# Middle stage of a three-stage kernel: the up product of fourteen token tiles in pairs, as seven Strassen block products

**Profiler page.** How to read it: one execution, slowest core, us unless ns; L and a number is a source line. 1 busy time by engine, 2 the same in 40 slices (tenths; PEclk the granted TensorE clock), 3 DMA queues, 4 the chain that set the end, 5 groups by cost and what they waited for, 6 DMA issues and landing times.

```text
span 600.1 us, 11053 instructions
## 1 busy us (share of the span) xinstructions
PE 579.2 (97%) x3555; PEld 475.8 (79%) x3556; DVE 314.8 (52%) x746; ACT 226.3 (38%) x709; POOL 152.6 (25%) x170
## 2 busy tenths in 40 slices
PE   5999999999999999999999999998999999999995
PEld 4777777768888788888888878987989974499894
DVE  5999999875666666665666623258212011130210
ACT  3788888743323333434343322212122221121120
POOL 5666666650101111234222300110000111101001
PEclk9999999999999999999999999999999999999999
DMA  9667777300000071000000000000960116300000
GB/s 178 155 165 171 176 173 192 80 21 19 17 17 36 17 276 41 18 23 29 17 17 17 35 2 18 33 35 1 368 244 17 49 36 215 128 8 34 15 17 35
DMA packets 68876, 47.22 MB, mean 79 GB/s; under 512 B 54744, under 2 KB 56760, under 8 KB 68848
## 3 DMA queue, kind: packets, MB, share of 16 engines
q1 hardware_dynamic: 64560, 40.49, 23.3%
q0 software_dynamic: 1920, 5.77, 2.6%
q10 hardware_dynamic: 2368, 0.59, 0.6%
HBM read 37.40 MB, written 9.96 MB: 79 GB/s over the span
## 4 chain that ended last, share of the span: by engine, by line
PE 91%; DVE 5%; issue 1%; DMA 1%; ACT 0%; POOL 0%; ACTq 0%; DVEq 0%; POOLq 0%
PE pair L1010 17%; PE bank L610 16%; PE pair L610 16%; PE bank L1025 16%; PE pair L743 5%; PE pair L771 3%; PE pair L1118 3%; PE pair L727 3%; PE pair L1711 2%; PE pair L1689 2%; PE pair L741 2%; PE bank L754 2%; PE bank L1138 1%; DVE arena L868 1%; DVE work L898 1%
## 5 line engine op out<-in xcount | busy, mean ns | idle before, releaser
L1010 PE MATMUL pair<-x_hi,lead_hi 128*128 128x256 f32 x288 | 82.1, 285 | 0.0
L1010 PE MATMUL pair<-x_lo,lead_hi 128*128 128x256 f32 x288 | 81.6, 283 | 0.0
L1010 PE MATMUL pair<-x_hi,lead_lo 128*128 128x256 f32 x288 | 81.6, 283 | 0.0
L1588 POOL TENSOR_TENSOR rstd<-ln_small 128x1 f32 (+1 forms) x18 | 25.4, 1411 | 169.3 <-DVE ln_small L678 169.3
L1081 POOL DMA_INDIRECT out<-work,lead_sidx x18 | 17.9, 992 | 187.6 <-ACT work L1065 156.4
L610 PE MATMUL pair<-w_hi,x_hi 128*128 128x512 f32 x144 | 58.7, 407 | 0.1
L610 PE MATMUL pair<-w_hi,x_lo 128*128 128x512 f32 x144 | 56.5, 393 | 0.0
L610 PE MATMUL bank<-w_hi,lnT_hi 128*128 128x512 f32 x144 | 56.3, 391 | 0.0
L1010 PEld LDWEIGHTS pair<-x_hi,lead_hi 128*128 128x128 f32 x288 | 55.3, 192 | 1.3 <-issue 0.8
L610 PE MATMUL pair<-w_lo,x_hi 128*128 128x512 f32 x144 | 56.2, 390 | 0.0
L610 PE MATMUL bank<-w_lo,lnT_hi 128*128 128x512 f32 x144 | 56.1, 390 | 0.0
(11 more groups left out here) (239 smaller groups left out, 1211.7 us busy)
## 6 DMA issues: line engine op xcount, KB each, us to landing
entry<-in_moe_w SPq DMA_DIRECT2D x12, 1024.0 KB, 9.9
arena<-in_q SPq DMA_DIRECT2D x32, 144.0 KB, 2.8
x_dram<-work SPq DMA_DIRECT2D x18, 256.0 KB, 2.0
arena<-in_moe_w SPq DMA_DIRECT2D x8, 512.0 KB, 7.7
arena<-in_k SPq DMA_DIRECT2D x28, 144.0 KB, 3.1
arena<-in_v SPq DMA_DIRECT2D x16, 144.0 KB, 2.2
work<-in_v SPq DMA_DIRECT2D x16, 135.0 KB
arena<-in_moe_w_in SPq DMA_DIRECT2D x8, 256.0 KB, 3.2
```

What stands on the lines that cost most here:

```text
L1010: ins = pe.matmul(lead_h_ps[n % 2][:, jj * BLK:(jj + 1) * BLK], a[:, w], b[:, x], start=(passes == 1), stop=(passes == 3 * KC))
L1588: pool.tensor_tensor(rstd[:, bass.ds(t, 1)], var_eps, minus_half, ALU.pow).then_inc(rstd_ready, 1)
```

**Old kernel.**

- time, median of 3 runs: 602.17 us (602.11 to 602.99)
- span of the profiled execution: 600.1 us
- TensorE busy: 579.2 us (97% of the span)
- VectorE busy: 314.8 us (52%)
- ScalarE busy: 226.3 us (38%)
- GpSimd busy: 152.6 us (25%)
- granted TensorE clock: 9 tenths or more of full speed in every one of 40 slices
- chain that ended last: TensorE 91%, VectorE 5%, issue 1%, DMA 1%
- up and down product (one source line) on that chain: 16% + 16% of the span
- GpSimd's low part of a lead weight, 128x1024 (7 timed): mean 2372 ns
- ScalarE's high part of a lead weight, 128x1024 (8 timed): mean 1036 ns

**Computes.**

```
x = attention(q, k, v)                  # 4 x 8 heads, 576 tokens, 64 wide; half local, half strided mask
x = x.transpose(0, 2, 1, 3).reshape(2304, 512)
# middle stage
h = x @ w_in                            # 512 -> 1024   (the up product)
e = exp(h - max(h)); solu = h * e / (sum(e) + 1e-9)
ln = (solu - mean) / sqrt(var + 1e-6) * g_ln
x2 = ln @ w_out                         # 1024 -> 512   (the down product)
# last stage: one of 8 experts per token
logits = x2 @ w_gate + modality_bias[modality_id]
e_idx = argmax(logits); gate = softmax(logits)[e_idx]
out[token] = gate * (relu(x2 @ w1[e_idx]) @ w2[e_idx])
```

**Patch.** Tiles 0 to 3 keep the up product of before. Tiles 4 to 17 are taken as seven pairs. For a pair, the 256 x 512 block of tokens times the 512 x 1024 weight is cut in two along each dimension, which gives eight products of a 128 x 256 block with a 256 x 512 block. They are replaced by seven products of sums (Strassen's scheme in Winograd's form), six matmuls of 128x512 each. The sums of weight blocks (`t1` to `t4`) are made once on GpSimd, ahead of the pairs, and stored in high and low parts where the lead expert's weights go later. The sums of token blocks (`s1` to `s4`) are made for each pair on GpSimd and split by ScalarE and GpSimd. Intermediate sums are accumulated in PSUM, with copies taken in between by ScalarE (`keep`) and three additions by VectorE (`add_up`); `h` of both tiles of a pair then lies in SBUF, except that of the plain tiles. The order of TensorE's work is laid out anew for a pair, and the loops over slots are unrolled. The lead expert's weights are split behind the last pair: the first half is loaded during the pairs, the second half after the last pair's products, into space that the up weights leave.

```diff
-        lead_raw = arena[:, 0:2 * KC * F]
+        lead_raw = arena[:, 0:KC * F]
+        lead_raw2 = entry0[:, 0:KC * F]
+
+        HK = KC // 2
+        TB = HK * HALF
+        t_raw = arena[:, KC * F:2 * KC * F]
+        h_late, p5_kept = t_raw[:, 0:FF], t_raw[:, FF:FF + HALF]
+        s_raw = t_raw[:, FF + HALF:FF + HALF + 2 * DM]
 
         bank = [ctx.enter_context(nc.psum_tensor(f"bank{i}", [P, HALF], F32)) for i in range(2)]
         pair2 = ctx.enter_context(nc.psum_tensor("pair2", [P, 2 * HALF], F32))
...
                     (NI, 0): [(1, 0, 2)], (NI, 1): [(1, 0, 3)], (NI, 2): [(1, 1, 0)]}
 
+        FIRST_PAIR = 2
+        PLAIN = 2 * FIRST_PAIR
+        LAST_PAIR = NT // 2 - 1
+        PAIRS = LAST_PAIR + 1 - FIRST_PAIR
...
+            sp.wait_ge(t_made, 4)
             sp.wait_ge(lead_chosen, 1)
             e = sp.value_load(lead_id[0:1, 0:1], min_val=0, max_val=E - 1)
             rows1 = w1.rearrange("e (c p) f -> e c p f", p=P)[bass.ds(e, 1)]
             rows2 = w2.rearrange("e (c p) d -> e c p d", p=P)[bass.ds(e, 1)]
             for n in range(4):
                 sp.dma_start(lead_raw[:, n * F:(n + 1) * F], rows1[:, n].rearrange("o p f -> (o p) f")).then_inc(lead_in, 16)
+            with sp.Fori(STORED, NT - 3) as t:
+                store(t)
+            sp.wait_ge(prod_ready, product(LAST_PAIR, PRODUCTS))
             for n in range(4):
-                sp.dma_start(lead_raw[:, (4 + n) * F:(5 + n) * F].rearrange("p (c d) -> p c d", c=2),
+                sp.dma_start(lead_raw2[:, n * F:(n + 1) * F].rearrange("p (c d) -> p c d", c=2),
                              rows2[:, 2 * n:2 * n + 2].rearrange("o c p d -> (o p) c d")).then_inc(lead_in, 16)
-            with sp.Fori(SNAP + 2, NT) as t:
...
+            def x_block(name):
+
+                kept = {"a11": (x_hi, x_lo, 0), "a12": (x_hi, x_lo, DM // 2), "a22": (x_hi, x_lo, DM)}
+                sums = {"s1": (0, 0), "s2": (0, DM // 2), "s4": (1, 0), "s3": (1, DM // 2)}
+                if name in kept:
+                    hi, lo, first = kept[name]
+                    return [(hi[:, first + c * P:first + (c + 1) * P], lo[:, first + c * P:first + (c + 1) * P])
+                            for c in range(HK)]
+                chunk, first = sums[name]
+                cols = [slice(HALF + first + c * P, HALF + first + (c + 1) * P) for c in range(HK)]
+                return [(wi_hi[:, chunk, x], wi_lo[:, chunk, x]) for x in cols]
+
+            def w_block(name):
+
+                kept = {"b11": (0, 0), "b21": (HK, 0), "b22": (HK, HALF)}
+                if name in kept:
+                    chunk, first = kept[name]
+                    return [(wi_hi[:, chunk + c, first:first + HALF], wi_lo[:, chunk + c, first:first + HALF])
+                            for c in range(HK)]
+                at_ = ("t1", "t3", "t2", "t4").index(name) * TB
+                return [(lead_hi[:, at_ + c * HALF:at_ + (c + 1) * HALF],
+                         lead_hi[:, 4 * TB + at_ + c * HALF:4 * TB + at_ + (c + 1) * HALF]) for c in range(HK)]
+
+            X_PS, W_PS, Y_PS = pair0[:, 0:HALF], pair0[:, HALF:2 * HALF], pair2[:, 0:HALF]
+
+            def multiply(ps, x_name, w_name, first):
+
+                three_passes(pe, ps, slice(0, HALF), x_block(x_name), w_block(w_name), first, True,
+                             more=not first).then_inc(prod_ready, 1)
+
+            def pair_slot(p):
+                k = p - FIRST_PAIR
+                begun = p > FIRST_PAIR
+                if begun:
+                    turn_ln(2 * p - 2, 0)
+                else:
+                    pe.wait_ge(solu_link, 5 * (PLAIN - 1) + 3)
+                    pe.wait_ge(t_split, 4)
+                pe.wait_ge(pair_xl, 5 * k + 1)
+                wait(pe, c21_out, k)
+                multiply(X_PS, "a11", "b11", True)
+                turn_x2(turned_pair(p))
+                if at(p, COUNTED):
+                    count_snap()
+                pe.wait_ge(pair_xl, 5 * k + 2)
+                wait(pe, c12_out, k)
+                multiply(W_PS, "s1", "t1", True)
+                if at(p, GATED):
+                    gate_logits(0)
+                wait(pe, c11_out, k)
+                multiply(Y_PS, "a12", "b21", True)
+                pe.wait_ge(a_kept, k + 1)
+                multiply(X_PS, "s2", "t2", False)
+                pe.wait_ge(pair_xl, 5 * k + 3)
+                pe.wait_ge(d_kept, k + 1)
+                multiply(W_PS, "s4", "b22", False)
+                if at(p, GATED):
+                    turn_logits(0)
+                if begun:
+                    down(2 * p - 2, 0)
+                    down(2 * p - 2, 1)
+                turn_ln(2 * p - 1, 1)
+                pe.wait_ge(pair_xl, 5 * k + 4)
+                pe.wait_ge(b_kept, k + 1)
+                multiply(X_PS, "s3", "t3", False)
+                if begun:
+                    turn_x2(2 * p - 2)
+                down(2 * p - 1, 0)
+                pe.wait_ge(pair_xl, 5 * k + 5)
+                pe.wait_ge(c22_out, k + 1)
+                multiply(X_PS, "a22", "t4", False)
+                down(2 * p - 1, 1)
...
+            for t in range(PLAIN):
+                plain_slot(t)
+            pairs_of(pe, pair_slot)
+
+            turn_ln(NT - 2, 0)
+            turn_x2(NT - 3)
+            gate_logits(1)
+            down(NT - 2, 0)
+            turn_logits(1)
+            down(NT - 2, 1)
+
+            turn_x2(NT - 2)
+            turn_ln(NT - 1, 1)
+            gate_logits(2)
+            lead_up(pe, 0, 0)
+            lead_up(pe, 0, 1)
+            turn_logits(2)
+            gate_logits(3)
+            down(NT - 1, 0)
+            turn_logits(3)
+            down(NT - 1, 1)
+
+            lead_up(pe, 0, 2)
+            turn_x2(NT - 1)
+            lead_up(pe, 0, 3)
+            gate_logits(4)
+            lead_down(pe, 0, 0)
...
+            ranks()
+
+
+        def pair_blocks(p, n, x_part, w_part):
+
+            x_all = xT[:, :].rearrange("p (c n) -> p c n", c=KC)
+            if n == 0:
+                return x_part[:, 0:DM].rearrange("p (c n) -> p c n", c=KC), x_all[:, :, bass.ds(2 * p * P, P)]
+            if n == 4:
+                return (x_part[:, DM:DM + HK * P].rearrange("p (c n) -> p c n", c=HK),
+                        x_all[:, HK:KC, bass.ds((2 * p + 1) * P, P)])
+            chunk, first, cols = ((0, 0, DM), (1, 0, DM // 2), (1, DM // 2, DM // 2))[n - 1]
+            at_ = chunk * DM + first
+            return w_part[:, chunk, HALF + first:HALF + first + cols], s_raw[:, at_:at_ + cols]
 
         def solu_act(act):
             def take_x2(t):
...
+            def round_pair(p, n):
+
+                k = p - FIRST_PAIR
+                if p == FIRST_PAIR:
+                    act.wait_ge(h_ready, PLAIN)
+                else:
+                    act.wait_ge(prod_ready, product(p - 1, (5, 5, 5, 6, 7)[n]))
+                if n in (1, 2, 3):
+                    act.wait_ge(s_made, k + 1)
+                dst, src = pair_blocks(p, n, x_hi, wi_hi)
+                act.copy(dst, src).then_inc(pair_xh, 1)
+
+            def keep(dst, src, n, p, kept):
+                act.wait_ge(prod_ready, product(p, n))
+                act.copy(dst, src).then_inc(kept, 1)
 
             def take_logits(g):
                 act.wait_ge(lgT_ready, g + 1)
...
+            def pair_slot(p):
+                k = p - FIRST_PAIR
+                begun = p > FIRST_PAIR
+                last = p == LAST_PAIR
+                take_x2(turned_pair(p))
+                if begun:
+                    round_ln(2 * p - 2, 0)
+                    round_ln(2 * p - 2, 1)
+                act.wait_ge(ln_turned, 2 * (2 * p - 1))
+                keep(solu[:, 0:HALF], pair0[:, 0:HALF], 1, p, a_kept)
+                take_x2T(turned_pair(p))
+                if at(p, GATED):
+                    take_logits(0)
+                if at(p, COUNTED):
                     exp_gates(1, 0, SNAP)
-
-            slots_of(act, slot)
+                wait(act, c22_out, k)
+                keep(p5_kept, pair0[:, HALF:2 * HALF], 2, p, d_kept)
+                keep(solu[:, HALF:2 * HALF], pair0[:, 0:HALF], 4, p, b_kept)
+                if not last:
+                    for n in range(3):
+                        round_pair(p + 1, n)
+                exp_h(act, 2 * p, 0)
+                if begun:
+                    take_x2(2 * p - 2)
+                round_ln(2 * p - 1, 0)
+                round_ln(2 * p - 1, 1)
+                if begun:
+                    take_x2T(2 * p - 2)
+                act.wait_ge(ln_turned, 2 * 2 * p)
+                keep(h_late[:, 0:HALF], pair0[:, 0:HALF], 7, p, c21_out)
+                if not last:
+                    round_pair(p + 1, 3)
+                    round_pair(p + 1, 4)
+                else:
+                    round_lead(0)
+                exp_h(act, 2 * p + 1, 1)
+
+            for t in range(PLAIN):
+                plain_slot(t)
+            pairs_of(act, pair_slot)
+
+            take_x2(NT - 3)
```

(246 more changed lines are left out.)

180 lines of the change are left out of this document (76 added, 104 removed).

**Predicted.** The prediction took TensorE to set the middle stage's pace, busy throughout at full clock. It summed 602.2 - 9.5 + 5.3 + 1.7 + 0.3 = 600.0 us, range 595.8 to 604.0.

**After the run.** Run time stayed within half a per cent, up by 0.19%.

In paired runs the changed kernel took 603.94 us (median of 12) against 602.93 us (median of 12) for the kernel before: ratio 1.0019, 95% interval 1.0011 to 1.0028. The profiled execution has a span of 602.2 us.

The account below looks back on a forecast made before the run.

Parts of the forecast that it names:

- 42 matmuls: Middle stage: six fewer matmuls for each of seven pairs, at 0.226 us each, save 9.5 us if other engines keep up.
- a wait in the first pair: First pair: TensorE idles 5.3 us, with about 2.4 us of work against a 7.7 us chain before tile 3's down product.
- waits behind the last pair: Behind the last pair: ScalarE rounds lead weights between evictions, and TensorE's short waits add up to 1.7 us.
- pairs with gating: Later pairs holding gating work: slack of about 0.7 us between chain and TensorE's work, 0.3 us lost in all.
- The wait costs what it lasts: First pair: the sum adds 5.3 us for TensorE's idling and no term for slower work after it.
- Nothing is lost ahead of the pairs: Stretch before the first pair: the sum has no term for time lost there.
- The strongest case against: Six later pairs: the 0.7 us slack is missing, each stalls TensorE by about 0.8 us, giving 604.5 us.

**Why the forecast of a gain was wrong.**

The forecast was 602.2 - 9.5 (42 matmuls) + 5.3 (a wait in the first pair) + 1.7 (waits behind the last pair) + 0.3 (pairs with gating) = 600.0 us, 2.2 us less than before. Measured was 1.1 us more than before, ratio 1.0019 (1.0011 to 1.0028). The forecast had the direction wrong.

**The main cause of the outcome is one wait of TensorE in the first pair, and the half clock that it left behind: about 7.5 us of the 9.5 us saved (5.37 + 2.1 in the trace).** The first pair has no down product of an earlier pair to put behind its fifth product, so TensorE stood still for 5.37 us until VectorE had gone through addition, maximum, scaling and statistics of tile 4 and then made the low part of tile 3. With ScalarE's and VectorE's order altered in that pair alone, so that the wait shrank to 0.57 us and the granted clock stayed at 1.00, the kernel took 597.86 us, 0.9915 of before (0.9895 to 0.9934), where the changed kernel took 603.94. The forecast had the wait itself; what it lacked is the half clock, the largest of four terms that were missing or too small (2.1, 1.0, 0.6 and 0.5 us, told below).

Point by point:

- *42 matmuls are worth 9.5 us, and the other engines keep up.* Right, to 0.2 us. In the changed kernel the transposes of the first tile of a pair start once per pair, in the kernel before those of the down result once per tile. TensorE's timeline, after and then before:

```profile
311.24 1.03 PE L1166 MATMUL pair<-ident,work 128*128 128x128 f32 x8
...
334.39 1.03 PE L1166 MATMUL pair<-ident,work 128*128 128x128 f32 x8
```

```profile
146.11 0.60 PE L1138 MATMUL bank<-ident,work 128*128 128x128 f32 x4
...
158.35 0.60 PE L1138 MATMUL bank<-ident,work 128*128 128x128 f32 x4
```

  A pair takes 23.15 us, two tiles took 2 x 12.24 = 24.48 us: 1.33 us less, where six matmuls at 0.227 make 1.36. Seven pairs make 9.3.
- *The first pair waits 5.3 us.* Right, and by the mechanism that was forecast: 5.37 us, for the chain of addition, maximum, exponential, scaling, statistics and low part.
- *The wait costs what it lasts: the sum has 5.3 us for the first pair and nothing for the work behind the wait.* **Wrong; this is the step that failed.** TensorE's granted clock fell from 1.00 (the 2.4 GHz level) to 0.50 (1.2 GHz) during the wait and was 0.50 until about 188 us, while TensorE was busy again from 183.8 on. With the wait filled by 23 matmuls whose product is not used, the clock stayed at 1.00 and the same work behind it took 6.9 us in place of 9.1: 2.1 us for the clock. In timed runs that kernel took 0.9995 of before (0.9983 to 1.0006), 1.4 us less than the changed kernel: without the half clock the kernel is level with the one before, no more. The Trainium skill, "TensorE: Matmul & The Clock Gate", section "Part 1: The HAM clock gate", says that the array's clock is halved for want of recent activity and released again by activity. The granted clock here agrees: 1.00 ahead of the wait, 0.50 behind it, and 1.00 again from 190 to 192 us, with TensorE at work all the while. It gives 426.7 ns between starts for 512 columns at the low level; the trace has 0.43 us.
- *Nothing is lost ahead of the pairs.* Wrong by about 1.0 us, a second term that the sum lacks: from the transposes of tile 0 to those of tile 2 it took 23.8 us before and 24.8 after. TensorE waited 0.81 us for VectorE's centring of tile 2, which took 3.36 us instead of 1.28 while GpSimd made the low parts of the weight sums.

```profile
159.56 1.09 PE L1166 MATMUL pair<-ident,work 128*128 128x128 f32 x8 [0.81 <-DVE work L726]
```

  With two of these low parts put behind it the centring took 1.28 us, but the first pair's token sums came later and TensorE waited 1.40 us there instead; that kernel took 1.0034 of before (1.0020 to 1.0048).
- *Waits behind the last pair: 1.7 us.* Too small by 0.6 us: three waits of 0.24, 0.51 and 0.78 us, and about 2.3 us in all; where the other 0.8 us lie was not found. From the transposes of tile 16 to the lead expert's first down product it is 33.33 us before, with 2.85 us of up product that the changed kernel has ahead of them, and 33.14 us after, with 0.36 us of transposes that the kernel before has ahead of them; 33.14 - 0.36 - (33.33 - 2.85) = 2.3.
- *0.3 us for pairs that also hold gating work (the choice of experts for the first tiles).* Too small: about 0.8 us. The two pairs with it took 24.9 and 24.1 us against 23.15 for the others, 2.7 us more, with one wait of 0.56 us in the pair where the lead expert is chosen. In the kernel before, the two tiles with it took 13.4 and 13.0 us against 12.24, 1.9 us more.
- *The strongest case against: 0.8 us of stall in each of six later pairs.* It did not happen: from the first transposes of the second pair to those behind the last one TensorE waited once, the 0.56 us above. The time ended on that side all the same, by a way that was not named.

With the measured terms, the stage comes to -9.3 + 5.4 + 2.1 + 1.0 + 2.3 + 0.8 = +2.3 us. The trace has +2.4. One profiled execution stands on each side; the timed runs have +1.1, and what the difference between the two comes from is not shown.

**What to carry to other kernels.**

When a scheme is run in groups, cost the first group by itself: it has the chains of a full group and not the work of an earlier one to cover them, and here that one place took 7.5 of 9.5 us. A wait of the engine that sets the pace is to be priced with what the engine does afterwards; look at the granted clock in the stretch behind it. The mending was cheap, a different order on two engines in one pair, and was worth 6 us (597.86 us in place of 603.94).

**What the runs showed of the hardware.**

- The clock: with TensorE still for 5.37 us the granted clock went from 1.00 to 0.50, and it was still 0.50 from 184 to 188 us, with TensorE at work. With only GpSimd's order changed the same wait of 5.37 us came back, and with it a granted clock of 0.50 to 0.53 from 182 to 188 us. With the wait at 0.57 us, or filled with matmuls, it was 1.00 in every stretch of the first pair.
- VectorE and GpSimd: a VectorE instruction that reads two large operands from SBUF was held by GpSimd subtractions that read SBUF, 3.36 us instead of 1.28, and ended 1.1 us after GpSimd's did. One that reads one operand from PSUM ran beside the same subtractions at its usual 0.69 us. The scaling of a pair's tile, which reads `h` from SBUF in the changed kernel, is of the first kind: with the wait taken away the scaling of tile 4 ran beside GpSimd's low parts and took 2.15 us, and 1.28 in the changed kernel, where it hardly met them. The Trainium skill, "SBUF — State Buffer", section "Who interferes with whom", says that a VectorE instruction with two SBUF inputs competes with a GpSimd one that reads SBUF, that the port pair they share is an exclusive lock, and that a VectorE instruction with at most one SBUF input, outside the modes that use two ports, does not compete. The times agree: 3.36 and 2.15 us with two SBUF inputs, 0.69 us with one.
